# Order of work around the first expert's first layer, and around the last expert's last two row blocks

## What was changed

Three things are reordered; the sums that are computed are the same.

- First expert, block 0 of the first layer on TensorE: `first_rows_in` takes the five passes with x's high parts first, each as soon as its third of x is there, and then the three passes with x's low parts. The old order waited for two thirds of the low parts before its first pass.
- First expert, VectorE and ScalarE: the split of piece 3 (w2's first) no longer stands ahead of the next search's first tests and of block 0's copies; piece 4 follows block 1, and the split of piece 5 stands after block 3 instead of after block 1.
- Last expert, TensorE: the output layer's last two blocks (`f` = 10 and 11) are taken tile of tokens by tile of tokens, both blocks for tile 0, then for tile 1, then for tile 2. The old order took block 10 for all three tiles and then block 11.

```diff
@@ vector
+                if first and m == 3:
+                    split_lo(dve, p, n_expert - 1)
...
         for a in range(3):
             x_part(0, a)
-        split_lo(dve, 0, 3)
         thresholds(1, 0)
         for m in range(2):
             h_part(0, m)
-            split_lo(dve, 0, 4 + m)
+            split_lo(dve, 0, 3 + m)
@@ scalar
             for m in range(2, M1):
                 h_part(p, m)
+                if isinstance(p, int) and p == 0 and m == 3:
+                    weights(p, n_expert - 1)
...
         for a in range(3):
             x_part(0, a)
-        weights(0, 3)
         for m in range(2):
             h_part(0, m)
-            weights(0, 4 + m)
+            weights(0, 3 + m)
@@ tensor
+        def first_rows_in():
+
+            pe.wait_ge(wt_lo, n_shared + 3)
+            cols = slice(0, P)
+            for a in range(3):
+                pe.wait_ge(x_hi_ready, a + 1)
+                for w in ((2 * a, 2 * a + 1) if a < 2 else (4,)):
+                    pe.matmul(ps[0][:, 0:CAP], W1[:, w, cols], x_hi[:, a, :], start=(w == 0), stop=False)
+            for a in range(3):
+                pe.wait_ge(x_lo_ready, a + 1)
+                ins = pe.matmul(ps[0][:, 0:CAP], W1[:, 2 * a, cols], x_lo[:, a, :], start=False, stop=(a == 2))
+            ins.then_inc(h_done, 1)
...
+        def last_rows(p):
+
+            for t in range(TT):
+                cols = slice(t * P, (t + 1) * P)
+                for f in (M2 - 2, M2 - 1):
+                    pe.wait_ge(p_lo_ready, M2 * p + f + 1)
+                    for n, (x, w) in enumerate(((h_hi, 0), (h_hi, 1), (h_lo, 0))):
+                        ins = pe.matmul(psOut[t][:, 0:DM], x[:, PS + f % SLOTS, cols], Wo[:, f, w, :], start=False,
+                                        stop=(f == M2 - 1 and n == 2))
+                if t < TT - 1:
+                    ins.then_inc(tile_done, 1)
+            ins.then_inc(out_done, 2)
...
-            for m in range(2):
-                if more:
+            if not more:
+                last_rows(p)
+            else:
+                for m in range(2):
                     ffn_in(r, m)
-                rows_out(p, M2 - 2 + m)
+                    rows_out(p, M2 - 2 + m)
...
-        for m in range(2):
-            ffn_in(0, m)
+        first_rows_in()
+        ffn_in(0, 1)
         expert(0, True)
```

More of the change, by code:

```diff
@@ L1078, in expert @@
             r = p + 1
+            first = isinstance(p, int) and p == 0
             def early(n):
```

## What the kernel has to compute

```python
def _moe_ref(x, w_gate, w1, w2):
    ...
    for e in range(E):                      # E = 8, 384 tokens each
        mask = assigned == e
        h = np.maximum(x[mask] @ w1[e], 0.0)      # 320 -> 1024
        out[mask] = h @ w2[e]                     # 1024 -> 320

def _moe2_ref(x, w_gate, w_val, w_out):
    gate = 1.0 / (1.0 + np.exp(-(x @ w_gate)))    # 320 -> 1536
    val = x @ w_val
    return (gate * val @ w_out).astype(np.float32)
```

## Baseline

| | |
|---|---|
| time, median of 3 | 856.67 us (856.3 to 858.87) |
| the profiled execution's own time | 857.54 us |
| its span in the profile | 855.6 us |
| TensorE matmul busy | 807.3 us, 94% |
| VectorE busy | 544.3 us, 64% |
| ScalarE busy | 293.9 us, 34% |
| GpSimd busy | 129.8 us, 15% |
| granted TensorE clock, mean | 0.973 |

### Profiler output for the unedited kernel

One profiled execution on the slowest core, in us unless ns is written; L12 is line 12 of the kernel. 1 busy time (PEld: TensorE's weight loads), 2 busy tenths in 40 slices (PEclk: granted clock), 3 DMA queues, 4 the chain that ended last, 5 costly groups with the idle time before them and its releaser, 6 DMA issues.

```text
span 855.6 us, 17707 instructions
## 1 busy us (share of the span) xinstructions
PE 807.3 (94%) x6511; PEld 766.4 (90%) x6511; DVE 544.3 (64%) x1412; ACT 293.9 (34%) x554; POOL 129.8 (15%) x154
## 2 busy tenths in 40 slices
PE   6999999945899999999999999999999999999995
PEld 3899999942889999998999899989999999999995
DVE  7878798868667556746764676567556743653221
ACT  5545545422323421431243134213421432342221
POOL 3423333333001010200021010102010210101001
PEclk9999999955999999999999999999999999999998
DMA  7788877244203101300130022003101300320000
GB/s 137 150 170 160 173 163 159 71 126 123 63 20 107 39 25 50 104 19 15 49 113 24 0 87 75 23 18 106 38 23 49 103 18 16 102 63 24 1 1 23
DMA packets 126883, 60.54 MB, mean 71 GB/s; under 512 B 106544, under 2 KB 120112, under 8 KB 126832
## 3 DMA queue, kind: packets, MB, share of 16 engines
q1 hardware_dynamic: 124144, 51.21, 24.5%
q0 software_dynamic: 2688, 8.65, 2.8%
HBM read 50.80 MB, written 9.04 MB: 70 GB/s over the span
## 4 chain that ended last, share of the span: by engine, by line
PE 82%; DVE 8%; DMA 2%; issue 2%; ACT 1%; SPq 1%; POOL 1%; DVEq 0%; ACTq 0%; POOLq 0%
PE ps L1354 41%; PE psOut L1405 15%; PE ps L1382 8%; PE psR L1313 4%; PE psI L491 3%; PE psS L480 2%; PE psT L462 2%; PE psJ L497 2%; PE psX L522 2%; PE psE L472 1%; DMA raw<-in_moe_w_dram 1%; PE psX L516 1%; PE psR L1342 1%; DVE shared L922 1%; PE psU L507 1%
## 5 line engine op out<-in xcount | busy, mean ns | idle before, releaser
L1354 PE MATMUL ps<-x_hi,Wgv 128*128 128x384 f32 x960 | 280.6, 342 | 0.7 <-DVE x_lo L1061 0.7
L1354 PE MATMUL ps<-x_lo,Wgv 128*128 128x384 f32 x576 | 193.7, 336 | 0.0
L1354 PEld LDWEIGHTS ps<-x_hi,Wgv 128*128 128x128 f32 x960 | 176.5, 188 | 1.3 <-DVE x_lo L1061 1.3
L1405 PE MATMUL psOut<-Wo,h_hi 128*128 128x320 f32 x576 | 127.8, 308 | 0.0
L1210 ACT ACTIVATE h_hi<-ps 128x384 fp32r<-128x384 f32 x96 | 47.3, 492 | 184.3 <-DVE ps L1068 184.3
L1354 PEld LDWEIGHTS ps<-x_lo,Wgv 128*128 128x128 f32 x576 | 108.3, 188 | 0.0
L1405 PEld LDWEIGHTS psOut<-Wo,h_hi 128*128 128x128 f32 x576 | 98.9, 188 | 0.0
L1382 PE MATMUL ps<-h_hi,W 128*128 128x384 f32 x320 | 93.9, 346 | 0.0
L1354 PE MATMUL ps<-x_hi,W 128*128 128x384 f32 x320 | 88.2, 340 | 2.0 <-DVE x_lo L1034 1.1
L1405 PE MATMUL psOut<-Wo,h_lo 128*128 128x320 f32 x288 | 88.9, 309 | 0.0
L1068 DVE TENSOR_TENSOR ps<-results,ps 128x384 f32<-128x384 f32 x96 | 53.9, 562 | 49.2 <-PE ps L1354 46.5
(11 more groups left out here) (204 smaller groups left out, 1282.2 us busy)
## 6 DMA issues: line engine op xcount, KB each, us to landing
raw<-in_moe_w_dram SPq DMA_DIRECT2D x15, 512.0 KB, 4.3
raw<-in_moe_w_dram SPq DMA_DIRECT2D x16, 480.0 KB, 3.6
raw<-in_moe_w_dram SPq DMA_DIRECT2D x16, 256.0 KB, 3.7
q_raw<-in_q_dram SPq DMA_DIRECT2D x24, 160.0 KB, 2.6
k_raw<-in_k_dram SPq DMA_DIRECT2D x24, 160.0 KB, 3.2
v_aug<-in_v_dram SPq DMA_DIRECT2D x24, 160.0 KB, 3.4
o_raw<-in_o_gate_dram SPq DMA_DIRECT2D x24, 160.0 KB, 3.5
x_dram<-x_sb SPq DMA_DIRECT2D x24, 160.0 KB, 2.1
```

Source lines behind the costliest of these rows:

```text
L1354: ins = pe.matmul(out_ap, parts(w, cols), x[:, a, :], start=(k == 0), stop=(k == len(passes) - 1))
L1405: ins = pe.matmul(psOut[t][:, 0:DM], x[:, PS + s, cols], Wo[:, f, w, :], start=(f == 0 and n == 0), stop=(f == M2 - 1 and n == 2))
```

## Expected

TensorE was taken as the limit nearly everywhere; 0.8 us at the head plus 0.6 us at the end gave 1.4 us, so 856.67 - 1.4 = 855.3 us, range 854.0 to 856.9.

## Timing with the edit

The kernel needs nearly the same time, 0.28% less.

| | before | after |
|---|---|---|
| time, median of 22 | 857.83 us (855.06 to 860.84) | 855.51 us (853.92 to 857.16) |
| ratio, 95% interval | | 0.9972 (0.9964 to 0.998) |
| span in the profile | 855.6 us | 852.7 us |
| TensorE matmul busy | 807.3 us | 805.2 us |

The kernel is 0.28% faster: by the ratio 2.4 us, between 1.7 and 3.1. The forecast time, 855.3, is close to the measured one, but partly by luck: the forecast started from 856.67 us, the median of three executions, where 22 give 857.83.

What follows compares the result with a forecast made beforehand.

Steps and rivals of the forecast that it cites:

- Removing 2 us of TensorE's gaps gives much less, because a later meeting holds TensorE: First expert, first layer: gaps of 1.05 and 0.94 us both go, but the search's small matmul limits the gain to 0.8 us.
- One copy behind the last split instead of three: about 0.85 us: First expert, VectorE ahead of the search's small matmul: waiting block copies fall from 1.40 to about 0.55 us.
- Piece 3's load and split stay where they were, so that the last split ends near 226.08 again: First expert, w2's last piece: its load still waits for piece 3's split, so its own split ends near 226.08 again.
- Everything behind moves up by the same: After the first expert's search matmul: all later work moves up by 0.8 us, since TensorE has no slack there.
- 0.6 us at the end: Last expert, output layer: block 11's first pass starts at 843.55 to 843.6, not 844.19; tile 0 and scatters come 0.6 us earlier.
- The other way round: First expert's weight loads: their chain through two raw buffers slips and run spread adds, giving near 857.5 us; no separate chance given.
- the term of the first expert: Head of the kernel: the search's small matmul starts near 226.85 instead of 227.67, a gain of 0.8 us.

## Review

### Why the change saved more than was forecast

**The main cause.** The change made the kernel 2.4 us faster (ratio 0.9972, 0.9964 to 0.998). The traces place 1.6 us of it in the first expert and 0.5 us at the end. In the first expert TensorE meets a small matmul of the next search, which waits for VectorE, and VectorE for the weights' last pieces. That meeting moved from 13.31 to 11.69 us after the first turn of x (TensorE's turning of the gathered rows, the last thing ahead of the changed work). 0.90 us of this is the new place of the last split, with one block copy behind it instead of three. The other 0.72 us is an earlier end of the split of w2's first piece (piece 3). That piece landed in 3.4 us instead of 4.2: one 16 KB packet of the instruction queue, which took 1.1 us and had started 0.9 us behind the issue of that load, came 3.1 us later in the changed program, when piece 3 had landed. There it met only the load of the next piece, which is not on the chain of waits.

**Which part of the change did it.** The new order of passes on TensorE moved the packet: with it alone the packet starts 4.2 us after the first turn of x, as in the whole change, and with the new splits alone 1.3 us after it, inside the load, as before. The same passes were needed a second time. In the new order of splits ScalarE copies block 0 before it splits piece 3, and the early passes let that copy start 3.20 us after the turn instead of 3.95. With the old passes the early landing would have been of little use: the split of piece 3 would have ended at about 6.7 us, as before, instead of 5.98; that is worked out from the trace of the new splits alone, and not run.

**Point by point.**

- *Removing 2 us of TensorE's gaps gives much less, because a later meeting holds TensorE.* Right. With the early passes alone, TensorE started 1.04 us earlier, but stood 0.81 us before block 4 and 0.53 us before the meeting, which came at 12.54 us; with the late first pass, the old splits and an early landing of the weights it came at 12.40. So in the old order of splits TensorE's early start by itself moved nothing.
- *One copy behind the last split instead of three: about 0.85 us.* Right: from the end of piece 3's split to the meeting it is 0.90 us less. With the last split alone put back, the meeting came 1.12 us later, 0.93 of it in the copies.
- *Piece 3's load and split stay where they were, so that the last split ends near 226.08 again.* This is the step that was off. The forecast put the first expert's gain at 0.8 us, where it measured 1.62, because it left piece 3's landing, 4.2 us behind its issue, as it was. About 0.8 to 0.9 us of those 4.2 belonged to the instruction packet and not to the load. With the warming matmuls alone cut into twice as many (the same columns, 44 more instructions) and the old order of work, the packet fell ahead of the load, piece 3 landed in 3.2 us, and the meeting came 12.40 instead of 13.31 us after the turn.
- *Everything behind moves up by the same.* Right: 615.3 us from the meeting to the last low part in both.
- *0.6 us at the end, since block 11 need not wait for two thirds of block 10.* Right: the first scatter moved up by 0.54 us against the last low part, and by 0.53 with the last expert's order alone changed.
- *The other way round: piece 3's split, now behind the tests and block 0's copy, makes the chain of loads slip.* It cost about 0.1 us of the 5.98, and no more because the early passes had block 0's result ready.

So the sum should have read 0.90 + 0.72 + 0.54, about 2.2 us, against 2.4 measured, with an interval of 1.7 to 3.1. In 857 us that changes little, but the term of the first expert was wrong by a factor of two, 0.8 for 1.6. That the forecast time, 855.3, lies so near to the measured 855.51 is in part luck: it started from a median of three, 856.67 us, that was 1.2 us below the median of 22, 857.83, and this covered the 1.0 us missing from the saving.

**How firm it is.** In three traces the packet fell in piece 3's load (0.9, 1.1 and 1.5 us long), and the landing was 4.1, 4.2 and 4.9 us. In seven it fell elsewhere, and the landing was 3.2 to 3.4 us. Each is one execution, but another load of 480 KB in the same traces goes the same way: 3.7 to 4.2 us in six with a packet near its start, 3.2 to 3.3 in four without. That moving the packet moves the meeting is shown with the old order of splits, by the trace; the times of the single parts are too near to 1 to show it (0.9997 for the passes alone, 0.9988 for the packet moved away). With the new order the split of piece 3 ended 5.98 us after the turn where the old order without the packet had 5.69: 0.2 us of the difference is the landing (3.4 and 3.2 us), 0.1 the wait for block 0's copy on VectorE. What the whole change takes with the packet in its load was tried three times and not reached. Nearest to it is the kernel with the new splits alone: a packet of 1.5 us in the load, and a meeting only 0.3 us earlier than before, with the 0.9 us behind the split gained and 0.65 lost ahead of it. Why another order of the same number of passes moves the packet, and why it jumped ahead of the turn with only 10 more instructions, stays open.

The Trainium skill, "Runtime: NRT & Kernel Launch", section "Instruction fetch mechanics", says that an engine's instructions are refilled in blocks of 16 KiB, 256 instructions, over a DMA queue of the sequencer's own, and that a crossing costs "one DMA tail-bump, mostly hidden". The size agrees with the 16 KB packets of this trace. TensorE's own gaps in this stretch (1.05, 0.94 and 0.42 us) are put down to VectorE and not to its instructions; what was not hidden was the wait of another transfer. The Trainium skill, "DMA: Bandwidth & Descriptors", section "Why a DMA increments its semaphore by 16 and not by 1", says that the semaphore climbs by one as each engine's data lands. By that, one engine held up for 1 us holds up the whole transfer's end. The landings above agree, but the records don't name a packet's engine, so that the engine with the instruction packet was the last one isn't shown.

### What to carry to other kernels

A load's time from issue to landing, read from one trace, is not a constant: look at what else moved in the same microseconds, the instruction queue too, before it enters a sum as "unchanged". Where several gaps lead to one later meeting point, price that meeting by its last chain (here load, split, load, split, copies), not by the gaps. To judge a few tenths of a microsecond, count in each trace from an event that the change can't touch: the spans here differed by up to 2.5 us ahead of any changed work.

### What the runs showed of the hardware that was not expected

- One 16 KB packet of the instruction queue takes 0.9 to 2.1 us (median about 1.0 in each trace), while the weight load's packets of 1280 bytes take 0.055 us in the median. Where it started 0.9 to 1.1 us behind the issue of a 480 KB load, the landing took 4.1 to 4.9 us instead of 3.2 to 3.4; in another load, where it started 3.2 us behind the issue, no cost shows.
- The packet starts behind the same number of TensorE's instructions every time: 3884 in three kernels with the old order of passes, 3915 in three with the new one.
- An edit that only changes the number of instructions moves it. With 44 more, and the same columns through TensorE, the first expert's meeting with the search came 0.9 us earlier. The ratio of that kernel, 0.9988 (0.9974 to 1.0001), is that of the reordered splits alone, 0.9989, but doesn't show a gain by itself.
